# A four-byte constant allocated first in SBUF instead of after the buffers of split activations and gated values

### What does this kernel compute?

```python
def _moe_ref(x, w_in, w_out):            # 3072 x 384, d_ff 2048
    h = x @ w_in
    relu6 = np.clip(h + 3.0, 0.0, 6.0)
    return (h * relu6 / 6.0) @ w_out

def _moe2_ref(x, w_a, w_b, w_out):       # 3072 x 384, d_ff 1536
    return ((x @ w_a) * (x @ w_b)) @ w_out

def reference(**kwargs):
    attn_out = _attn_ref(**attn_kwargs)
    x = attn_out.transpose(0, 2, 1, 3).reshape(B * S, H * D)
    x = _moe_ref(x=x, **moe_kwargs)
    return _moe2_ref(x=x, **moe2_kwargs)
```

### Which lines change?

The 4-byte-per-partition tensor `three` (the constant 3.0, a bias for ScalarE) is allocated first and not fifth. Tensors are laid out one behind the other within a partition. X, XS0, act0 and G0 have sizes of 36864, 12288, 2048 and 4096 bytes in a partition, all multiples of 512; so have the weights and the buffers behind them. X, XS0, act0 and G0 move up by what `three` takes; everything behind keeps its address.

```diff
+        three = alloc(top, "three", [P, 1])
         X = alloc(top, "X", [P, KT, TOK])
         XS0 = alloc(top, "XS0", [P, 2, KT, TB], f32r)
         act0 = alloc(top, "act0", [P, TB])
         G0 = alloc(top, "G0", [P, 2, TB], f32r)
-        three = alloc(top, "three", [P, 1])
```

### What did one profiled run look like?

One profiled execution on the slowest core, in us unless ns is written; L12 is line 12 of the kernel. 1 busy time (PEld: TensorE's weight loads), 2 busy tenths in 40 slices (PEclk: granted clock), 3 DMA queues, 4 the chain that ended last, 5 costly groups with the idle time before them and its releaser, 6 DMA issues.

```text
span 1062.1 us, 25784 instructions
## 1 busy us (share of the span) xinstructions
PE 1022.5 (96%) x11576; PEld 872.4 (82%) x11576; DVE 453.4 (43%) x761; ACT 349.5 (33%) x603; POOL 125.2 (12%) x129
## 2 busy tenths in 40 slices
PE   5699899999999999999999999999999999999998
PEld 5688888787878777899999988888888888888886
DVE  6495867575747573434434423223222222232221
ACT  1445153434342433433435432212212221221222
POOL 2272620202010200200001530000000000000000
PEclk9979899999999999999999999999999999999999
DMA  6631211111112000000002300000000000000000
GB/s 216 244 121 47 83 55 74 61 69 67 63 33 97 23 17 22 31 1 1 2 1 89 130 5 1 4 27 1 30 1 1 30 0 1 30 1 1 30 1 30
DMA packets 15756, 46.21 MB, mean 44 GB/s; under 512 B 2720, under 2 KB 3616, under 8 KB 15648
## 3 DMA queue, kind: packets, MB, share of 16 engines
q1 hardware_dynamic: 15648, 44.58, 11.7%
HBM read 38.67 MB, written 4.72 MB: 41 GB/s over the span
## 4 chain that ended last, share of the span: by engine, by line
PE 92%; DVE 4%; issue 2%; ACT 1%; DMA 0%; ACTq 0%; DVEq 0%
PE h_ps L432 47%; PE acc_ps L447 33%; PE att_ps L355 5%; DVE rkwd L515 2%; PE att_ps L403 2%; PE att_ps L391 1%; PE att_ps L367 1%; PE att_ps L380 1%; PE att_ps L341 1%; DVE A L489 1%; DVE A L501 1%; DMA rkwd<-rkw_in 0%; ACT G L685 0%; DVE G L556 0%; DVE act L548 0%
## 5 line engine op out<-in xcount | busy, mean ns | idle before, releaser
L432 PE MATMUL h_ps<-XS,W_rest 128*128 128x512 f32 x1080 | 258.3, 392 | 0.0
L432 PEld LDWEIGHTS h_ps<-XS,W_rest 128*128 128x128 f32 x1080 | 202.8, 188 | 45.8
L432 PE MATMUL h_ps<-XS,W 128*128 128x384 f32 (+1 forms) x1008 | 231.2, 375 | 5.4 <-issue 4.9
L447 PE MATMUL acc_ps<-G,W 128*128 128x384 f32 (+1 forms) x1008 | 222.5, 365 | 0.0
L556 DVE TENSOR_TENSOR G<-act,G 128x512 fp32r<-128x512 f32 (+1 forms) x184 | 125.3, 681 | 193.2 <-ACT G L685 193.2
L432 PEld LDWEIGHTS h_ps<-XS,W 128*128 128x128 f32 x1008 | 183.8, 193 | 24.7 <-issue 5.7
L447 PEld LDWEIGHTS acc_ps<-G,W 128*128 128x128 f32 x1008 | 183.8, 190 | 19.8
L685 ACT ACTIVATE G<-act 128x512 fp32r<-128x512 f32 (+1 forms) x184 | 109.4, 595 | 195.4 <-PE acc_ps L447 108.6
L551 DVE TENSOR_TENSOR act<-act,h_ps 128x512 f32<-128x512 f32 x72 | 49.5, 688 | 288.7 <-ACT act L674 288.7
L674 ACT ACTIVATE act<-h_ps 128x512 f32<-128x512 f32 x72 | 43.0, 597 | 284.6 <-PE h_ps L432 284.6
L447 PE MATMUL acc_ps<-G,W_rest 128*128 128x512 f32 x540 | 134.1, 393 | 0.8 <-DVE G L556 0.8
(11 more groups left out here) (40 smaller groups left out, 472.8 us busy)
## 6 DMA issues: line engine op xcount, KB each, us to landing
rkwd<-rkw_in SPq DMA_DIRECT2D x16, 768.0 KB, 6.2
rkwd<-rkw_in SPq DMA_DIRECT2D x16, 384.0 KB, 6.8
rkwd<-v_in SPq DMA_DIRECT2D x16, 384.0 KB, 5.9
W_raw<-w_in SPq DMA_DIRECT2D x16, 384.0 KB, 6.1
W_rest_raw<-w_in SPq DMA_DIRECT2D x10, 576.0 KB, 3.6
out<-X SPq DMA_DIRECT2D x18, 256.0 KB, 2.2
X<-Y SPq DMA_DIRECT2D x48, 24.0 KB, 1.9
W_first_raw<-w_in SPq DMA_DIRECT2D x2, 576.0 KB, 4.2
```

Source lines behind the costliest of these rows:

```text
L432: last = nc.tensor.matmul(h_ps[i][:, 0:w], weights(second, f, wp, half * DM + k * P), XS[x_buffer(t)][:, xp, k, 0:w], start=(p == 0 and k ...
L447: last = nc.tensor.matmul(acc_ps[:, k, 0:w], weights(second, f, wp, at + k * P), G[buffer(n)][:, gp, 0:w], start=(f == 0 and p == 0), stop ...
```

### How fast was the old version?

| | |
|---|---|
| time, median of 3 runs | 1067.81 us (1065.94 to 1068.16) |
| profiled execution | 1063.87 us, span 1062.1 us |
| TensorE matmul / weight load busy | 1022.5 us (96%) / 872.4 us (82%) |
| VectorE / ScalarE / GpSimd busy | 453.4 (43%) / 349.5 (33%) / 125.2 (12%) us |
| chain that ended last | PE 92%, DVE 4%, issue 2%, ACT 1% |
| of it, hidden matmuls (L432) / projections (L447) | 47% / 33% |
| L432 from XS, W_rest, 128x512 | 1080 matmuls, 392 ns each by the record |

### What did the forecast say?

TensorE was taken to bound the kernel, busy for 96% of the span and holding 92% of the chain of waits. Gains of 4.1, 2.2 and 4 us, together 10.3 us, gave 1057.5 us, range 1051 to 1066.

### Faster or slower?

Run time went down by 1.1%.

The kernel with the constant in front takes 1053.9 us (median, 1052.32 to 1056.31) against 1065.5 us for the kernel before, now over six executions (the three behind the 1067.8 us of the table above, and three more of 1063.9 to 1065.1 us): ratio 0.989, 95% interval 0.987 to 0.991, faster by 1.1% or 11.6 us. The profiled execution has a span of 1050.4 us (before 1062.1 us).

What follows compares the result with a forecast made beforehand.

Steps and rivals of the forecast that it cites:

- The split of blocks by buffer: Second product: tiles in blocks reading XS0 take 0.115 us longer than in XS1's; 36 tiles give a gain of 4.1 us.
- The alternation of even and odd tiles: Second product: periods alternate between 6.24 and 6.30 us, read as G1 and G0; 36 tiles x 0.06 gain 2.2 us.
- Attention's stage: First product, blocks 1 to 3: 48 tiles with 512 columns gain at most 5.5 us, of which 4 us counted.
- The tiles with 384 columns: Four tiles take 12.56 us from XS1 and 12.53 us from XS0, so nothing to win there.
- The weaker rival: XS1's blocks are faster for where they lie, not for their offset; then nothing changes; chance of same 0.13.
- The strongest way to slower: XS0, slow by place, loses its 512-byte boundary: 6.4 ns more per wide matmul, some 9.7 us, 1077 us; chance slower 0.07.

### Why was the prediction right?

The main cause: a 512-column matmul takes 6.7 ns longer from start to start (233.3 against 226.7 ns, at the full granted clock) when its moving operand (the activations or gated values that stream through the array) begins 32 bytes below the weights, counted modulo 256 bytes. Before, the first pair of buffers (XS0 for activations, G0 for gated values) stood so and the second pair did not; after, none does. In the second product, 972 matmuls read the first pair, and TensorE is busy without a gap (420.00 of the 420 us from 620 to 1040 us), so each stall counts in full: that stretch fell from 440.59 to 434.11 us.

- **The split of blocks by buffer.** The prediction read the cost out of the kernel before: tiles of blocks that read XS0 were 0.115 us longer than those that read XS1. Charged to 36 tiles of the second product, that was 4.1 us. With XS0 moved alone, the stretch of the second product fell from 440.59 to 436.43 us, 4.16 us. Right.
- **The alternation of even and odd tiles.** It was read as the gated values' buffer, 0.06 us for 36 tiles, 2.2 us. Moving G0 as well took the stretch from 436.43 to 434.11 us, 2.32 us. Right; together 6.48 us, which is 972 matmuls of 6.67 ns. The two terms are not quite independent: with G0 moved alone the stretch took 439.17 us, a gain of 1.42 us, since a stall at XS0 is carried over into up to five of the matmuls behind it.
- **Attention's stage.** The prediction counted 4 us of at most 5.5 for 48 wide tiles, all taken to read XS0 and G0 (four of them, 57 to 63, read G1, which makes the most 5.3). The 4 of 5.5 was a guess. The pair of profiles shows 4.27 us. Over all profiles the same point is reached at 456.5 to 457.9 us with XS0 and G0 both 32 bytes off (three kernels) and at 452.3 to 455.8 us with all at one offset in this stage (four kernels): 3.0 us on average, and between those four the same point varies by 3.6 us (granted clock 0.97 up to 440 us in the pair of profiles). The term is right within that, and no run shows it more closely.
- **The tiles with 384 columns.** "Nothing to win there" was the step that failed, by 1 us. The blocks of XS0 and of XS1 took the same time because both were slowed: on average matmuls started 174.4 to 174.6 ns apart inside the groups of all three blocks before, and 173.3 to 173.6 ns after. Each of these blocks mixed operands at the weights' offset with others 32 bytes below it (G0 beside XS1, G1 beside XS0); with all of them 32 bytes below, this width lost nothing. Comparing two cases showed no difference, and no difference was taken for no cost. The stretch fell from 155.98 to 154.99 us.
- **The weaker rival, that the place and not the offset is fast.** With all buffers at the offset that XS0 had before (128) the kernel took 1052.2 us; with the buffers where the change puts them and the weights 32 bytes further it took 1064.3 us, the time of before. So it is neither the place nor the absolute offset, but the distance to the weights.
- **The strongest way to slower**, that XS0 loses a boundary it needs, did not come about: XS0 began at 128 modulo 512 and had no such boundary, and with the weights at its own offset it runs at 226.7 ns at 128 and at 160.

The sum, 10.3 us, became 6.48 + 0.99 + 3.0 to 4.3 = 10.5 to 11.7 us by the traces, 11.6 us by the medians. 1057.5 us was forecast and 1053.9 us measured. Of the 3.6 us between them 2.3 us are the time before, which is 1065.5 us over six executions instead of the 1067.8 us over three that the forecast started from, and 1.3 us are the gain.

What the cause is beneath that stays partly open. TensorE loads weights while it streams: each load starts 2 to 4 ns after a matmul and takes 188 ns. The stall shows in the distance between matmuls and in their records (389 to 396 ns), not in the weight load's (188 ns in both), and it depends on the distance between the two operands. Whether the weights in use or those being loaded are the other party could not be settled: moving the low weight parts alone by 32 bytes lengthened the matmul during which they are loaded (400 ns) but also the one before any of them is loaded (395 ns), and with the moving operands at the low parts' offset no pass was clean. A stall is also carried over: behind a stalled group the next two distances were 230 and 236 ns, which is the size of these differences. With the low parts 256 bytes away instead of 32, all passes were clean (389 ns).

The Trainium skill, SBUF — State Buffer ("SBUF: two separate sides"), says that TensorE's SBUF port never waits on anyone, and TensorE: Matmul & The Clock Gate ("Step-by-step: what each phase is for") that the streaming operand and the weights have two independent read ports, so that loading the next weights takes no read bandwidth from the running matmul. By these pages the distance between the two operands would change nothing. The traces here do not bear that out for 512 columns: 233.3 ns from start to start with the moving operand 32 bytes below the weights, 226.7 ns at one offset. They do not show which of the two statements fails. The measurement decides.

### What carries over to other kernels?

When TensorE has no gaps, compare the start-to-start distances of matmuls of one shape by buffer: two buffers that take turns are an experiment the kernel has already made, and 3% of a wide matmul (6.7 of 226.7 ns) hid in 32 bytes. Lay out operands that stream and weights so that they begin at the same offset modulo 256 bytes (equal offsets were the safest here), and keep odd-sized small tensors ahead of or behind all of them, not in between. When two variants show the same time, check that neither pays before writing off the case: look for an absolute floor, not only for a difference.

### What did the runs show of the hardware that was not expected?

- The cost is not a yes or no. With 512 columns, in kernels that mix several distances, +64 bytes costs 2.7 ns a matmul, -32 about 6.9, +4 7.4 and +32 11.7; +256 and 0 cost nothing. The neighbours are part of it: with all moving operands at +32, a wide matmul of the first product lost 6.7 ns (233.4 ns), as with all at -32 (233.2 to 233.3 ns).
- It depends on the width: 32 bytes below the weights costs 6.7 ns with 512 columns, and nothing (173.3 ns) with 384 columns, as long as all moving operands stand so. Mixed with operands at the weights' offset, 384 columns lost 1.0 to 1.1 ns each on average before. 32 bytes above the weights they lost 3.3 ns (176.6 ns), though all moving operands stood so: for this width up and down differ.
- It outlives its cause: after a group that stood apart, up to five aligned matmuls are still slow (230, 236, 228, 233, 231 ns, then 227).
- Slow matmuls come in pairs, 235 and 232 ns, without any difference between the two in the program.
